# Convolution stage: one VectorE instruction for each pair of products, one GpSimd sum for each crossed pair, and the subtraction for the next inputs placed before the spectrum product

### What does this kernel compute?

```python
h_filt = (np.maximum(pos_emb @ w1, 0.0) @ w2) * window      # filter, (S, D)
u = x * v                                                   # x, v: (2, 11456, 128) float32
L = 2 * S
Uf = np.fft.rfft(u, n=L, axis=1)
Hf = np.fft.rfft(h_filt, n=L, axis=0)
y = np.fft.irfft(Uf * Hf[None, :, :], n=L, axis=1)[:, :S, :]
attn_out = x * y
# then two layers: the expert of each row by argmax(x @ w_gate),
# out = gate_w * (relu(xe @ w1[e]) @ w2[e])
```

### Which lines change?

- `twice`: the two products (with cosines, with sines) become one instruction. Its first input is read twice by a step of zero; the tables are stored side by side, with the signs in them for the two rotations.
- `crossed`: the add and the subtract of GpSimd become one add for z and w, whose second operand is read with its halves in reverse order. The sums for y stay two instructions.
- Stages 1 and 3 write their result to PSUM in another order of the same elements.
- `split_u` of the next pair stands before `times_spectrum(i - 1, 0)` instead of after `rotate1(i, 2)`.
- The lower part `ulow` has the addresses of `us`; the loads into `us` and the copy of the taps therefore wait for stage 1 of the pair two before (`s1_done`), where they waited for its split.

```diff
-            "tw_c": np.cos(t1), "tw_s": np.sin(t1),
+            "tw": np.concatenate([np.cos(t1), np.cos(t1), -np.sin(t1), np.sin(t1)], 1),
...
+        ulow = Space(nc, conv.at).take("ulow", [P, 2, 6, N2], F32R)
         us = sb("us", [P, 2, 6, N2], stack=conv)
...
-        uparts = sb("uparts", [P, 2, 2, 6, N2], F32R, stack=conv)
+        uhigh = sb("uhigh", [P, 2, 6, N2], F32R, stack=conv)
...
                 def load_uv(i, r):
-                    wait(sp, u_split, i - 1)
+                    wait(sp, s1_done, 3 * i - 3)
...
                 def stage_taps(i, r):
-                    wait(act, u_split, i - 1)
+                    wait(act, s1_done, 3 * i - 3)
...
                 def stage1(i, j, r):
-                        o = bank[0:N2, b, :].rearrange("p (a t k) -> p a t k", a=2, t=2)[:, :, t, :]
+                        o = bank[0:N2, b, 256 * t:256 * t + 256].rearrange("p (a k) -> p a k", a=2)
...
-                def twice(src, cos, sin, rows, width, s, done):
-                    a, b = tmp[0:rows, s, 0, 0:width], tmp[0:rows, s, 1, 0:width]
-                    n = cos.shape[1]
-                    v = src.rearrange("p (a n) -> p a n", n=n)
-                    shape = [rows, width // n, n]
-                    nc.vector.tensor_tensor(a.rearrange("p (a n) -> p a n", n=n), v,
-                                            cos.unsqueeze(1).broadcast_to(shape), ALU.mult)
-                    nc.vector.tensor_tensor(b.rearrange("p (a n) -> p a n", n=n), v,
-                                            sin.unsqueeze(1).broadcast_to(shape), ALU.mult).then_inc(done, 1)
+                def twice(src, table, runs, rows, s, done):
+                    n = table.shape[2]
+                    shape = [rows, 2, runs, n]
+                    nc.vector.tensor_tensor(
+                        tmp[0:rows, s, :, 0:runs * n].rearrange("p k (a n) -> p k a n", n=n),
+                        src.rearrange("p (a n) -> p a n", n=n).unsqueeze(1).broadcast_to(shape),
+                        table.unsqueeze(2).broadcast_to(shape), ALU.mult).then_inc(done, 1)
...
                 def body(i, half, r, known):
...
                         rotate1(i, 1, r)
+                    if on(i, known, 0) and not (peeled and i == PAIRS - 1):
+                        split_u(i + 1, 1 - r)
                     if on(i, known, 1):
                         wait(dve, w_ready, 2 * (i - 3) + 1)
                         times_spectrum(i - 1, 0, r)
                     if on(i, known, 0):
                         dve.wait_ge(z_ready, 3 * i + 1)
                         rotate1(i, 2, r)
-                    if on(i, known, 0) and not (peeled and i == PAIRS - 1):
-                        split_u(i + 1, 1 - r)
...
-                def sums(src, dst, half_w, minus_first):
-                    (a, b), h = src, half_w
-                    re_op, im_op = (ALU.subtract, ALU.add) if minus_first else (ALU.add, ALU.subtract)
-                    nc.gpsimd.tensor_tensor(dst[0], a[:, 0:h], b[:, h:2 * h], re_op)
-                    return nc.gpsimd.tensor_tensor(dst[1], a[:, h:2 * h], b[:, 0:h], im_op)
+                def crossed(s, rows, n, dst):
+                    a, b = (tmp[0:rows, s, k, 0:4 * n].rearrange("p (t a n) -> p a t n", t=2, a=2) for k in range(2))
+                    return nc.gpsimd.tensor_tensor(dst, a, b[:, ::-1, :, :], ALU.add)
...
                 def make_z(i, j, r):
-                    sums(parts(N2, SLOT[f"z{j}"]), (z[:, 0:256], z[:, 256:512]), 256,
-                         False).then_inc(z_ready, 1)
+                    crossed(SLOT[f"z{j}"], N2, N1,
+                            zb[:, r, j, :].rearrange("p (a t n) -> p a t n", a=2, t=2)).then_inc(z_ready, 1)
```

More of the change, by code:

```diff
@@ L63, in dft_tables @@
         "f1": np.concatenate([np.cos(f1), -np.sin(f1)], 1),
-        "tw_c": np.cos(t1), "tw_s": np.sin(t1),
-        "f2_c": np.cos(f2), "f2_s": np.sin(f2), "f2_ns": -np.sin(f2),
+        "tw": np.concatenate([np.cos(t1), np.cos(t1), -np.sin(t1), np.sin(t1)], 1),
+        "f2": np.concatenate([np.cos(f2), np.sin(f2), -np.sin(f2)], 1),
         "g3_re": np.concatenate([np.cos(f2), np.sin(f2)], 1),
         "g3_im": np.concatenate([-np.sin(f2), np.cos(f2)], 1),
-        "tw3_c": np.cos(t1).T, "tw3_s": np.sin(t1).T,
+        "tw3": np.concatenate([np.cos(t1).T, np.cos(t1).T, np.sin(t1).T, -np.sin(t1).T], 1),
         "f4_c": np.cos(f1).T / N, "f4_ns": -np.sin(f1).T / N,
@@ L342, in stage_taps @@
                     act.wait_ge(gated, i + 1)
-                    wait(act, s1_done, 3 * i - 3)
-                    nc.scalar.activation(uparts[:, r, 0].rearrange("p s n -> p (s n)"),
+                    nc.scalar.activation(uhigh[:, r].rearrange("p s n -> p (s n)"),
                                          us[:, r].rearrange("p s n -> p (s n)"), ACT.Copy).then_inc(u_hi, 1)
@@ L367, in stage1 @@
                     for t in range(2):
-                        u = [uparts[:, r, a, (4 if j == 0 else 2 * (j - 1)) + t, :] for a in range(2)]
+                        at = (4 if j == 0 else 2 * (j - 1)) + t
+                        u = [uhigh[:, r, at, :], ulow[:, r, at, :]]
                         f = [f1_parts[:, a, :].rearrange("p (a k) -> p a k", a=2) for a in range(2)]
-                        o = bank[0:N2, b, :].rearrange("p (a t k) -> p a t k", a=2, t=2)[:, :, t, :]
+                        o = bank[0:N2, b, 256 * t:256 * t + 256].rearrange("p (a k) -> p a k", a=2)
                         pe.matmul(o, u[0], f[0], start=True, stop=False)
@@ L382, in stage2 @@
                     o, z = bank[0:N2, 2 + j, :], zb[:, r, j, :]
[L383 to L387, removed]
+                    re, im = slice(0, 256), slice(256, 512)
+                    f = const("f2").rearrange("p (c k) -> p c k", c=3)
+                    pe.matmul(o[:, re], f[:, 0], z[:, re], start=True, stop=False)
+                    pe.matmul(o[:, re], f[:, 1], z[:, im], start=False, stop=True)
+                    pe.matmul(o[:, im], f[:, 0], z[:, im], start=True, stop=False)
+                    mm = pe.matmul(o[:, im], f[:, 2], z[:, re], start=False, stop=True)
+                    mm.then_inc(s2_done, 1)
                 def stage3(k, j, r):
@@ L392, in stage3 @@
                     for b in range(2):
-                        o = bank[:, 5 + j, 0:4 * N2].rearrange("p (a t n) -> p a t n", a=2, t=2)[:, :, b, :]
+                        o = bank[:, 5 + j, 2 * b * N2:2 * (b + 1) * N2].rearrange("p (a n) -> p a n", a=2)
                         for a, g in enumerate(("g3_re", "g3_im")):
@@ L430, in _, with turning @@
             def _(dve):
-                def twice(src, cos, sin, rows, width, s, done):
-                    a, b = tmp[0:rows, s, 0, 0:width], tmp[0:rows, s, 1, 0:width]
-                    n = cos.shape[1]
-                    v = src.rearrange("p (a n) -> p a n", n=n)
-                    shape = [rows, width // n, n]
-                    nc.vector.tensor_tensor(a.rearrange("p (a n) -> p a n", n=n), v,
-                                            cos.unsqueeze(1).broadcast_to(shape), ALU.mult)
-                    nc.vector.tensor_tensor(b.rearrange("p (a n) -> p a n", n=n), v,
-                                            sin.unsqueeze(1).broadcast_to(shape), ALU.mult).then_inc(done, 1)
+                def twice(src, table, runs, rows, s, done):
[5 more added lines that the diff above has]
+                        table.unsqueeze(2).broadcast_to(shape), ALU.mult).then_inc(done, 1)
+                def turning(name):
+                    return const(name).rearrange("p (k n) -> p k n", k=2)
                 def split_u(i, r):
                     dve.wait_ge(u_hi, i + 1)
-                    nc.vector.tensor_tensor(uparts[:, r, 1].rearrange("p s n -> p (s n)"),
-                                            us[:, r].rearrange("p s n -> p (s n)"),
-                                            uparts[:, r, 0].rearrange("p s n -> p (s n)").bitcast(F32),
+                    raw = us[:, r].rearrange("p s n -> p (s n)")
+                    nc.vector.tensor_tensor(ulow[:, r].rearrange("p s n -> p (s n)"), raw,
+                                            uhigh[:, r].rearrange("p s n -> p (s n)").bitcast(F32),
                                             ALU.subtract).then_inc(u_split, 1)
@@ L449, in rotate1 @@
                     dve.wait_ge(s1_done, 3 * i + j + 1)
-                    twice(bank[0:N2, (3 * r + j) % 2, :], const("tw_c"), const("tw_s"), N2, 512,
-                          SLOT[f"z{j}"], rot1)
+                    twice(bank[0:N2, (3 * r + j) % 2, :], turning("tw"), 2, N2, SLOT[f"z{j}"], rot1)
                 def times_spectrum(k, j, r):
@@ L455, in times_spectrum @@
                     dve.wait_ge(spectrum, k + 1)
-                    twice(bank[0:N2, 3 + j, :], hs[:, 1 - r, 0, j, :], hs[:, 1 - r, 1, j, :], N2, 512,
-                          SLOT[f"y{j}"], spec_mul)
+                    twice(bank[0:N2, 3 + j, :], hs[:, 1 - r, :, j, :], 4, N2, SLOT[f"y{j}"], spec_mul)
```

(26 more changed lines are left out.)

### Where does the old version spend its time?

The page is one execution under the profiler, slowest core; times in us unless marked ns, Lnnn a source line. Parts: engine busy times, 40 slices in busy tenths (PEclk is TensorE's granted clock), DMA queues, the critical chain, the costliest instruction groups (busy, mean ns, idle before and its releaser), DMA issues.

```text
span 2203.4 us, 37642 instructions
## 1 busy us (share of the span) xinstructions
PE 2052.3 (93%) x11012; PEld 1694.7 (77%) x11012; DVE 1643.7 (75%) x3538; ACT 966.2 (44%) x1655; POOL 1307.1 (59%) x1554
## 2 busy tenths in 40 slices
PE   7999999999999894699999999988399999999996
PEld 5888888888888653488888888887378888888896
DVE  3888888888888659677777777766477777777785
ACT  2111111111111060367676676666256666666674
POOL 1999999999999630446666666544313333333342
PEclk8999999999999995699999999999699999999998
DMA  3111111111111144111111111112701111111110
GB/s 106 45 50 50 50 50 50 50 50 50 50 50 50 48 197 148 33 28 43 43 43 44 43 43 42 37 31 26 212 20 43 47 46 44 47 47 42 35 42 18
DMA packets 96260, 120.85 MB, mean 55 GB/s; under 512 B 14942, under 2 KB 83682, under 8 KB 95362
## 3 DMA queue, kind: packets, MB, share of 16 engines
q1 hardware_dynamic: 75330, 81.72, 12.7%
q0 software_dynamic: 18624, 36.51, 6.0%
q10 hardware_dynamic: 2176, 1.07, 0.2%
HBM read 82.42 MB, written 38.71 MB: 55 GB/s over the span
## 4 chain that ended last, share of the span: by engine, by line
PE 50%; DVE 2%; ACT 2%; issue 2%; SPq 1%; DMA 1%; POOL 1%; DVEq 0%; ACTq 0%; POOLq 0%
PE bank L1204 8%; PE bank L1206 8%; PE bank L1205 8%; PE bank L1539 7%; PE bank L1541 7%; PE bank L1540 7%; PE bank L1242 2%; PE bank L1199 1%; PE bank L1534 1%; SPq L1156 1%; PE bank L1576 1%; DVE w2s L1679 1%; ACT w2s L1604 1%; ACT ht L1615 1%; DMA w_next<-w2b 0%
## 5 line engine op out<-in xcount | busy, mean ns | idle before, releaser
L1522 POOL DMA_INDIRECT out<-orow,xg_b x194 | 194.9, 1005 | 423.9 <-DVE orow L1688 372.4
L1357 DVE SCALAR_TENSOR_TENSOR ht<-bank,ht 128x512 fp32r<-128x512 f32 x388 | 266.8, 688 | 163.7 <-ACT ht L1294 159.6
L1667 DVE SCALAR_TENSOR_TENSOR ht<-bank,ht 128x512 fp32r<-128x512 f32 x388 | 259.5, 687 | 151.4 <-ACT ht L1615 145.4
L1615 ACT ACTIVATE ht<-bank 128x512 fp32r<-128x512 f32 x388 | 229.0, 599 | 217.6 <-PE bank L1541 217.6
L1177 POOL DMA_INDIRECT regions<-srow,place_a x194 | 193.0, 995 | 209.7 <-DVE place_a L1448 164.6
L1294 ACT ACTIVATE ht<-bank 128x512 fp32r<-128x512 f32 x388 | 230.0, 593 | 174.5 <-PE bank L1206 174.2
L344 ACT ACTIVATE uparts<-us 128x540 fp32r<-128x540 f32 x64 | 41.9, 654 | 589.1 <-PE bank L373 482.6
L1167 POOL DMA_INDIRECT xg_a<-token_rows,pick x194 | 209.5, 1080 | 148.9 <-issue 148.9
L436 DVE TENSOR_TENSOR tmp<-bank,consts 90x512 f32<-90x512 f32 (+1 forms) x320 | 197.6, 618 | 50.3 <-POOL yb L520 37.1
L519 POOL TENSOR_TENSOR side<-tmp 90x256 f32<-90x256 f32 (+1 forms) x320 | 213.0, 666 | 17.7 <-DVE tmp L438 13.1
L520 POOL TENSOR_TENSOR side<-tmp 90x256 f32<-90x256 f32 (+1 forms) x320 | 212.8, 665 | 0.0
(11 more groups left out here) (235 smaller groups left out, 5410.4 us busy)
## 6 DMA issues: line engine op xcount, KB each, us to landing
us<-xc SPq DMA_DIRECT2D x64, 180.0 KB, 2.4
vs<-vc SPq DMA_DIRECT2D x64, 180.0 KB, 2.3
xe<-xc SPq DMA_DIRECT2D x64, 180.0 KB, 2.3
xg_b<-regions SPq DMA_DIRECT2D x41, 260.0 KB, 2.8
token_rows<-big SPq DMA_DIRECT2D x3, 2580.0 KB, 8.2
w_parts<-w1a SPq DMA_DIRECT2D x8, 512.0 KB, 7.3
w_whole<-w2a SPq DMA_DIRECT2D x8, 512.0 KB, 7.9
w_next<-w1b SPq DMA_DIRECT2D x8, 512.0 KB
```

Source lines behind the costliest of these rows:

```text
L1357: V.scalar_tensor_tensor(ht[:, 1, cols], bank[:, g % 4, :], 0.0, ht[:, 0, cols].bitcast(F32), ALU.max, ALU.subtract).then_inc(hid_lo, 1)
L1615: nc.scalar.activation(ht[:, 0, 512 * g:512 * g + 512], bank[:, g % 4, :], ACT.Relu).then_inc(hid_hi, 1)
L1667: V.scalar_tensor_tensor(ht[:, 1, cols], bank[:, g % 4, :], 0.0, ht[:, 0, cols].bitcast(F32), ALU.max, ALU.subtract).then_inc(hid_lo, 1)
```

### How fast was the old version?

| what | value |
|---|---|
| time, median of 3 runs | 2204.75 us (2202.8 to 2204.94) |
| the profiled execution: time, span | 2205.18 us, 2203.4 us |
| mean granted clock of TensorE | 0.961 of full speed |
| TensorE matmul busy | 2052.3 us (93%) |
| VectorE busy | 1643.7 us (75%) |
| ScalarE busy | 966.2 us (44%) |
| GpSimd busy | 1307.1 us (59%) |

### What happened to the run time?

About level: a run takes 0.46% less time than it did.

| what | before | after |
|---|---|---|
| time, median | 2204.67 us (2202.8 to 2208.27, 6 runs) | 2193.98 us (2192.69 to 2197.96, 6 runs) |
| ratio after to before | | 0.9954, 95% interval 0.9942 to 0.9967 |
| the profiled execution: time, span | 2205.18, 2203.4 us | 2192.74, 2190.9 us |
| VectorE busy | 1643.7 us | 1623.4 us |
| GpSimd busy | 1307.1 us | 1226.8 us |

The kernel became 10.7 us faster. Measured again later on another chip, it took 2194.39 us beside 2204.04 us for the kernel before (ratio 0.9959, 0.9946 to 0.9973).

A forecast was written before the change was run, and what follows sets the result against it. It took the loop to run at GpSimd's pace, 10.98 us a pair, just above TensorE's floor of 10.75. Gaining 0.23 us times 64 pairs, about 15 us, gave 2204.75 - 15 = 2190 us, range 2180 to 2204.

The forecast's parts named there:

- TensorE loses 0.23 us a pair to a wait of its weight load, so its floor is 10.75 us.: Convolution loop: stage 1's weight load waits for VectorE's products, 9.6 us over 41 pairs; floor 10.98 - 0.23 = 10.75 us.
- The sum: Whole kernel: 0.23 us times 64 pairs, about 15 us, taken from 2204.75 us gives 2190 us.
- The loop runs at GpSimd's pace, just above TensorE's own.: Convolution loop: GpSimd, busy 147.24 of 150 us, sets the 10.98 us a pair, just above TensorE's 10.75.
- GpSimd gets back about 0.7 us a pair and falls to about 10.3.: Loop: five of seven double sums a pair become single, about 0.17 us an instruction; GpSimd falls to about 10.3 us.
- The strongest way to the other side: GpSimd reads the reversed, four-dimensional pattern more slowly.: Combined sums at 1.7 us instead of 1.46: 12.2 us a pair, about 2280 us; slower by over 0.2%: chance 0.12.
- VectorE loses seven instruction starts of some 0.1 us each, and the split moves into the wait for the spectrum.: VectorE in the loop: seven fewer starts of some 0.1 us; the split fills the 0.94 us wait for ScalarE's spectrum.
- The later loads have microseconds of slack.: Loads that now wait longer before starting: claimed to have microseconds to spare.
- The layers behind are untouched.: Layers after the convolution: claimed untouched by the change, with no term in the forecast time.

### Why was the prediction right in its time and wrong in its reason?

**The main cause, first.** The subtraction for the next pair's inputs was moved ahead in VectorE's order, and that shortened the start of the convolution. Of the 12.5 us between the two profiled executions 7.2 us were won inside the convolution, and 5.9 of these in its first two steps from pair to pair, which took 6.9 and 11.6 us before and 5.4 and 7.2 us after. Before, TensorE waited there for the subtraction, which stood behind a spectrum product and a rotation. Its idle time in the two steps fell from 3.6 to 1.3 us. The larger part is the clock: before, TensorE did 10.5 us of its work in these steps at a granted clock of 0.50, after only 3.5 us, and half of the difference, 3.5 us, is an estimate of what that cost. With the old order put back in the first three bodies alone, the gap before the second pair (2.0 us) and the half clock in the second step came back, the steps returned to 6.2 and 11.9 us, and the convolution grew by 5.4 us, in a second trace by 5.2 us.

What this start is worth at the end is less certain. The same edit lengthened the whole kernel by only 2.0 and 2.6 us in the medians, with intervals that overlap those of the kernel after. Nor does one part give the whole gain: the order alone took 2199.6 us and the combined instructions alone 2201.5 us, each beside 2204.5 us for the kernel before, and both together 2194.0 us beside 2204.7. The combined instructions are needed to keep what the start wins: with the new order in the first three bodies and the old separate instructions, the two steps behind the first ones took 2.3 us longer, the convolution was 3.0 us shorter in the trace, and the kernel ended at 2202.6 us beside 2204.0 us, within its uncertainty.

**"TensorE loses 0.23 us a pair to a wait of its weight load, so its floor is 10.75 us."** This is the step that failed. The wait was real in the trace and cost next to nothing, so the term of about 15 us measured 1.4 us. In the kernel before:

```profile
406.61 0.59 PE L386 MATMUL bank<-side,consts 90*90 90x256 f32 x2
...
407.00 0.15 PEld L371 LDWEIGHTS bank<-f_parts,uparts 128*90 128x90 f32 x1 [0.22 <-DVE tmp L438]
...
407.19 0.28 PE L372 MATMUL bank<-f_parts,uparts 128*90 128x256 f32 x1
```

and in the kernel after, without the wait:

```profile
400.66 0.59 PE L389 MATMUL bank<-side,consts 90*90 90x256 f32 x2
...
400.87 0.16 PEld L372 LDWEIGHTS bank<-f_parts,uhigh 128*90 128x90 f32 x1
...
401.21 0.28 PE L373 MATMUL bank<-f_parts,uhigh 128*90 128x256 f32 x1
```

The weight load began 0.39 us after the last matmuls of stage 2 had, instead of 0.21 us, but these ran for 0.59 us, to 407.20. The second matmul of stage 1 came 0.58 us after them with the wait and 0.55 us without it. So the wait cost 0.03 us, and the loop gained 0.026 us a pair (10.999 to 10.973). The window of the loop had hinted at it: matmuls busy for 150.00 of 150 us, weight loads for 123.01. The Trainium skill, TensorE: Matmul & The Clock Gate, section "Architectural detail: the array is 16× 32×32, not 1× 128×128", says that TensorE's queue can pull weight loads ahead of matmuls still in flight; the trace agrees, since the load stands inside the run of the matmul before it. The sum "0.23 us times 64 pairs is about 15 us" should have been 0.026 us times 58, about 1.5 us; the trace has 1.4.

**"The loop runs at GpSimd's pace, just above TensorE's own."** Right at most for 0.03 us a pair, and not for 0.23. Any relief removed it: the subtraction moved alone gave 10.967 us a pair, though GpSimd kept its two instructions for each sum (it was busy for 142.86 us of 150 then, instead of 147.24), and the combined instructions alone gave 10.973, as both together did. With 1.29 us of matmuls a pair left out of the kernel after, the pair fell to 9.90 us, so TensorE was the limit there.

**"GpSimd gets back about 0.7 us a pair and falls to about 10.3."** The combined sums gave this 0.7 us; the total was sized too low. In the loop GpSimd's busy time fell by 16.3 us in 150, 1.2 us a pair, from 10.8 to 9.6 us. The prediction's own price, 0.17 us for each of five instructions, would have been 0.83 us. A combined sum of 360 elements took 0.82 us where two took 1.13; one of 512 took 1.27 us undisturbed and 1.43 on average, against 1.46. The rest came from a term that the prediction did not have: the sums for y, unchanged as instructions, went from 968 and 871 ns to 730 and 724 ns, because the subtraction no longer ran beside them. Instead it ran beside a sum for z, and there it took 1.04 us where it had taken 0.70 in the loop. The Trainium skill, SBUF — State Buffer, section "SBUF: two separate sides", says that a VectorE operation with two SBUF inputs and a GpSimd operation that reads SBUF take the ports they share in turn, one blocking the other; the trace agrees in that one of the two is long wherever they overlap. GpSimd's time was not the limit, so none of this reached the end in the loop.

**"The strongest way to the other side: GpSimd reads the reversed, four-dimensional pattern more slowly."** It did not: 1.27 us undisturbed for 512 elements is what 0.17 us and 2.2 ns an element give (1.30).

**"VectorE loses seven instruction starts of some 0.1 us each, and the split moves into the wait for the spectrum."** The right way. Where two products of 512 elements took 1.28 us together, one of 1024 took 1.21 us, 0.07 us less, and VectorE's busy time in the loop fell from 127.96 to 123.36 us of 150. The wait for ScalarE's spectrum, 0.94 us a pair, is gone from the waits of the loop; VectorE waits 1.6 us a pair for TensorE's last stage instead. None of it was the limit.

**"The later loads have microseconds of slack."** Nothing speaks against it: no wait for a DMA stands among the waits of the loop after.

**"The layers behind are untouched."** Their code is, their time was not. In the two profiled executions 5.5 of 12.5 us came from behind the last pair's start. Of these, 2.4 us are one wait of TensorE for a DMA between the two layers of experts, 26.0 us before and 23.6 after. The other 3.1 us go with the granted clock, which stood at 0.50 for 156.1 us there before and for 142.7 us after. The kernel with the old order in the first three bodies, traced twice, differed from itself by 5.2 us in the same stretch, with the wait at 23.1 us both times and the half clock at 135.3 and 155.6 us. So the clock there also changes from one execution to the next, and it is open whether the change itself shortens it.

**The sum.** Of its 15 us the mechanism gave 1.4 us. The start of the convolution and the stretch behind it were not in the sum at all, and that they happened to fill its place is luck.

### What carries over to other kernels?

Read a wait of the weight loads beside the matmul that is still running: if the wait ends first, next to nothing is lost. Here a window with matmuls busy for all of its time was within 0.03 us a pair of its floor, whatever waits the other engines showed. In a skewed loop of few rounds look at the first bodies by themselves, since an engine's fixed order, harmless once the loop is full, can put the next pair's inputs behind work that waits for this pair's results. Read the granted clock of each first step beside its waits, since a gap can cost more by the clock than by its own length. A gain in the ramp stays only if the engines behind can follow, so test the order and the lighter instructions alone and together. Before time is put down to untouched code, compare its granted clock and its longest waits in several traces.

### What did the runs show of the hardware?

- Putting two VectorE products of 512 elements into one of 1024 saved little: they started 0.60 us apart and the second took 0.68, 1.28 us together, against 1.21 us for the one.
- GpSimd took the operand with reversed halves at no cost that shows: 823 ns for 360 elements, where the plain product of 360 elements into `us` took 958 ns. The same sum without the reversal was not run.
- A VectorE subtraction of 540 elements with two SBUF inputs made a sum of GpSimd that ran beside it longer: 1.24 us instead of 0.72 for 256 elements in the kernel before, 1.52 us instead of 1.27 for 512 elements in the kernel after.
- In the ramp, gaps of TensorE of 2.0 to 2.4 us were followed in all five traces that had them by a second step at a mean granted clock of 0.71 to 0.74, and gaps of at most 1.3 us in five others by one at 1.00.
- In the layers behind, the same program took 5.2 us longer with 20.3 us more at a granted clock of 0.50.
- TensorE idle for 1.58 us early in the convolution was followed by 10 us at a granted clock of 0.50 in one trace, and the two steps around both took 6.9 us longer than in the kernel before. In the trace of another kernel with nearly the same idle time (1.59 us) the clock stayed at 1.00, and the same two steps took 2.3 us longer. The difference, 4.6 us, is three times the whole gain of the loop.
